# Four small moves in a fused attention and two-layer kernel: an addition to ScalarE, a load issued earlier, a gate ahead of three roundings, a load in two parts

### Which function is being tuned?

```python
scores = scale * np.matmul(q, k.transpose(0, 1, 3, 2))      # q, k, v: (4, 8, 576, 64)
thresh = np.max(scores, axis=-1, keepdims=True) - tau
scores = np.where(scores >= thresh, scores, -1000000000.0)
attn = np.exp(scores - np.max(scores, axis=-1, keepdims=True))
attn = attn / (np.sum(attn, axis=-1, keepdims=True) + 1e-09)
x = np.matmul(attn, v)                                      # laid out as (2304, 512)

h = x @ w_in1;  g = h * np.tanh(softplus(h));          x = g @ w_out1   # w_in: (512, 2048)
h = x @ w_in2;  g = h * np.clip(h + 3.0, 0.0, 6.0) / 6; out = g @ w_out2
```

### What does the change do?

Four things. ScalarE, with an activation of Relu with a bias of 1e-9, writes the totals of all pairs but the last. The first load of raw input weights is issued behind the values of the pair before the last, ahead of two stores, eight loads and the last values. In the last quad of each layer 2 round ScalarE runs the gate of the quad before ahead of three roundings of `g`. The loads of output weights inside the downward part are issued as two at slot 36 and two at slot 44.

```diff
@@ load_prep_out
-            def load_prep_out(layer, u):
+            def load_prep_out(layer, u, rows=(0, 1)):
                 unit = QUADS * layer + u
                 after(sp, prep_out_stored, 32 * unit)
-                for o in range(2):
+                for o in rows:
@@ SyncE, end of the attention
             load_values(ITS - 1, 0)
+            load_raw(0, 0)
             store_prep_high(0, ITS - 2)
             store_prep_low(0, ITS - 2)
             load_prep_in(0, ITS - 1)
             load_prep_out(0, ITS - 1)
             load_values(ITS - 1, 1)
-            load_raw(0, 0)
@@ SyncE, downward part
-                    if unit + 1 < LATE_UNITS and s == 36:
-                        load_prep_out(*late_unit(unit + 1))
+                    if unit + 1 < LATE_UNITS and s in (36, 44):
+                        load_prep_out(*late_unit(unit + 1), ((36, 44).index(s),))
@@ ScalarE, attention
+            def take_totals(pair, b):
+
+                act.wait_ge(probs_ready, (pair + 1) * PAIR_TILES)
+                after(act, recips_ready, pair - 1)
+                nc.scalar.activation(totals[:, b, :], sums[:, b, :], ACT.Relu, bias=least_sum[:, :], scale=1.0).then_inc(totals_ready, 1)
...
                 if even(i) and t >= PAIR_TILES:
+                    if i == 0 and pair >= 0:
+                        take_totals(pair, pair % 2)
@@ ScalarE, upward part
                     if q + 1 < QUADS:
                         round_w(r, q + 1, 0)
-                    else:
+                    elif not layer_of(r):
                         for s in range(3):
                             round_g(r, s)
                     if q > 0:
                         gate(r, q - 1, B21)
+                    if q + 1 == QUADS and layer_of(r):
+                        for s in range(3):
+                            round_g(r, s)
@@ VectorE
             def take_recips(pair, b):
-                dve.wait_ge(probs_ready, (pair + 1) * PAIR_TILES)
-                nc.vector.tensor_scalar(totals[:, b, :], sums[:, b, :], 1e-9, None, ALU.add).then_inc(totals_ready, 1)
+                if pair == PAIRS - 1:
+                    dve.wait_ge(probs_ready, (pair + 1) * PAIR_TILES)
+                    nc.vector.tensor_scalar(totals[:, b, :], sums[:, b, :], 1e-9, None, ALU.add).then_inc(totals_ready, 1)
                 dve.wait_ge(totals_ready, pair + 1)
```

More of the change, by code:

```diff
@@ L110, in attention_and_layers @@
     half_one = place("half_one", [P, 1])
+    least_sum = place("least_sum", [P, 1])
     neg_max = place("neg_max", [P, 3])
@@ L781, in _ @@
             pe.wait_ge(ident_ready, 1)
-            pe.wait_ge(cleared, HEADS_IT + 2)
+            pe.wait_ge(cleared, HEADS_IT + 3)
             for s in range(TILES_IT):
@@ L903, in _ @@
             nc.scalar.preload_act_table_set("exp_and_others")
-            act.wait_ge(cleared, HEADS_IT + 2)
+            act.wait_ge(cleared, HEADS_IT + 3)
             def round_k(k):
@@ L1148, in _ @@
             nc.vector.memset(half_one[:, :], 0.5).then_inc(cleared, 1)
+            nc.vector.memset(least_sum[:, :], 1e-9).then_inc(cleared, 1)
             dve.wait_ge(tau_loaded, 16)
@@ L1453, in _ @@
             pool.wait_ge(tau_ready, 2)
-            pool.wait_ge(cleared, HEADS_IT + 2)
+            pool.wait_ge(cleared, HEADS_IT + 3)
             def split_head(k):
```

### Where does the old version spend its time?

The page is one execution under the profiler, slowest core; times in us unless marked ns, Lnnn a source line. Parts: engine busy times, 40 slices in busy tenths (PEclk is TensorE's granted clock), DMA queues, the critical chain, the costliest instruction groups (busy, mean ns, idle before and its releaser), DMA issues.

```text
span 1017.2 us, 20176 instructions
## 1 busy us (share of the span) xinstructions
PE 996.9 (98%) x6984; PEld 932.1 (92%) x6984; DVE 867.3 (85%) x1694; ACT 626.5 (62%) x1145; POOL 504.1 (50%) x512
## 2 busy tenths in 40 slices
PE   5999999999999999999999999999999999999998
PEld 4777778777779999999999999999999999999998
DVE  7999999998966999789997999777996789967884
ACT  5777777778764666466655576456564556645543
POOL 6877678678856810486008820376005740077200
PEclk9999999999999999999999999999999999999999
DMA  6599999899855999499986899444795358753765
GB/s 183 161 249 266 256 251 276 234 267 257 235 170 174 287 319 384 153 286 325 319 303 209 285 304 372 159 151 165 259 312 161 111 199 299 237 161 109 242 240 161
DMA packets 146083, 241.45 MB, mean 237 GB/s; under 512 B 11072, under 2 KB 79168, under 8 KB 145984
## 3 DMA queue, kind: packets, MB, share of 16 engines
q1 hardware_dynamic: 145984, 240.17, 73.6%
HBM read 164.76 MB, written 50.59 MB: 212 GB/s over the span
## 4 chain that ended last, share of the span: by engine, by line
PE 62%; DVE 6%; ACT 5%; issue 3%; DMA 2%; SPq 1%; DVEq 0%; ACTq 0%
PE banks L817 7%; PE banks L818 7%; PE banks L819 7%; PE banks L854 6%; PE banks L853 6%; PE banks L852 6%; PE banks L860 5%; PE banks L861 5%; PE banks L862 5%; ACT relu L1052 3%; PE banks L732 2%; PE banks L673 2%; PE banks L694 2%; DMA ring<-w_out_mix 1%; DVE first_kept L1258 1%
## 5 line engine op out<-in xcount | busy, mean ns | idle before, releaser
L1563 POOL TENSOR_TENSOR ring<-raw,ring 128x256 fp32r<-128x256 f32 x336 | 282.0, 875 | 375.4 <-ACT ring L1017 375.4
L817 PE MATMUL banks<-x_high,ring 128*128 128x384 f32 x672 | 225.8, 336 | 0.6 <-DVE first_kept L1258 0.6
L819 PE MATMUL banks<-x_high,ring 128*128 128x384 f32 x672 | 224.7, 334 | 0.0
L818 PE MATMUL banks<-x_low,ring 128*128 128x384 f32 x672 | 224.6, 334 | 0.0
L854 PE MATMUL banks<-ring,g_low 128*128 128x256 f32 x504 | 142.6, 283 | 0.0
L853 PE MATMUL banks<-ring,g_high 128*128 128x256 f32 x504 | 142.6, 283 | 0.0
L852 PE MATMUL banks<-ring,g_high 128*128 128x256 f32 x504 | 142.6, 283 | 0.0
L950 ACT ACTIVATE exps<-banks,neg_max 128x576 f32<-128x576 f32 x144 | 107.0, 744 | 36.8 <-DVE neg_max L1204 35.9
L817 PEld LDWEIGHTS banks<-x_high,ring 128*128 128x128 f32 x672 | 126.1, 188 | 3.3 <-issue 1.7
L1178 DVE SCALAR_TENSOR_TENSOR probs<-banks,thresh,exps 128x576 f32<-128x576 f32 x144 | 117.2, 814 | 11.2 <-ACT exps L950 4.9
L818 PEld LDWEIGHTS banks<-x_low,ring 128*128 128x128 f32 x672 | 126.2, 188 | 0.0
(11 more groups left out here) (115 smaller groups left out, 2127.0 us busy)
## 6 DMA issues: line engine op xcount, KB each, us to landing
ring<-w_out_mix SPq DMA_DIRECT2D x168, 512.0 KB, 4.9
raw<-w_in_mix SPq DMA_DIRECT2D x48, 896.0 KB, 5.9
w_in_mix<-prep_in SPq DMA_DIRECT2D x18, 896.0 KB, 6.3
w_out_mix<-prep_high SPq DMA_DIRECT2D x16, 896.0 KB, 4.8
w_out_mix<-prep_low SPq DMA_DIRECT2D x16, 896.0 KB, 6.8
prep_in<-w_in SPq DMA_DIRECT2D x64, 128.0 KB, 3.1
prep_out<-w_out SPq DMA_DIRECT2D x64, 128.0 KB, 2.6
k_high<-k_two_high SPq DMA_DIRECT2D x56, 144.0 KB, 3.1
```

The lines of the kernel that those rows point to most:

```text
L817: nc.tensor.matmul(dst, w[:, 0, cols], high, start=(t == 0 and m < 4), stop=False, skip_group_check=True)
L818: nc.tensor.matmul(dst, w[:, 0, cols], low, start=False, stop=False, skip_group_check=True)
L819: mm = nc.tensor.matmul(dst, w[:, 1, cols], high, start=False, stop=(t == KH - 1), skip_group_check=True)
L1563: nc.gpsimd.tensor_tensor(ring_slot(slot)[:, 1, :], raw[q % 2][:, m, :], f32(ring_slot(slot)[:, 0, :]), ALU.subtract).then_inc(w_low_ready, 1)
```

### How fast was the old version?

| | before |
|---|---|
| median of 3 runs | 1020.76 us (1019.26 to 1021.08) |
| the profiled execution | 1019.16 us, its span 1017.2 us |
| TensorE busy | 996.9 us (98%) |
| VectorE busy | 867.3 us (85%) |
| ScalarE busy | 626.5 us (62%) |
| GpSimd busy | 504.1 us (50%) |
| moved by DMA | 241.45 MB, 237 GB/s on average |
| granted TensorE clock | full in all 40 slices |

### Did it help?

The kernel needs nearly the same time, 0.46% less.

The changed kernel takes 1015.34 us in the median against 1020.25 us for the kernel before, run on the same chip. The ratio is 0.9954, with a 95% interval of 0.9942 to 0.9965, which is 3.6 to 5.9 us off. One of the six runs of the changed kernel took 3423 us; it counts as disturbed, and the ratio leaves it out. The direction was as forecast.

A forecast was written before the change was run, and what follows sets the result against it. TensorE was taken as the limit almost everywhere, busy 98% of the span, so only its remaining waits could be won: 1.8 + 1.1 + 0.1 + 0.2 = 3.2 us off 1020.76 us, predicting 1017.5 us, range 1015.6 to 1019.6 us.

The forecast's parts named there:

- Adding the least sums on ScalarE takes 0.16 us off VectorE once a pair, about 0.1 us in all.: In attention's pairs: the addition leaves VectorE, but VectorE and ScalarE already idle there, so about 0.1 us in all.
- The early raw load gives 1.8 us.: At the end of attention: raw weights issued at about 273 land before ScalarE asks, shortening TensorE's 2.1 us wait; 1.8 us.
- The gate ahead of three roundings gives 0.36 us three times, 1.1 us.: Last quad of layer 2 rounds: gate first ends VectorE's late additions and TensorE's 0.36 us delay, three times; 1.1 us.
- Two parts of the output weights give 0.2 us.: Output weight loads in the downward part: splitting wins at most the one 0.4 us wait on the ring; taken as 0.2 us.
- Slower if Relu loads a table.: Between attention's exponentials: 1.3 us table loads, twice for each of 15 pairs, perhaps 25 us reaching TensorE; 1045 us; slower 0.05.

### Why was the prediction too small?

**The measured gain has one main cause: two chains of work ended at the same place, and the change shortened both.** Around 290 us, at the end of attention, ScalarE's first rounding of raw weights stands ahead of a copy that TensorE needs. It starts when both the computing and the raw load have arrived. On the side of computing, VectorE's small addition waited for GpSimd up to 2.43 us at a time, 9.6 us in sum, and made the pairs late. In the profile of the kernel before all 11 additions over 0.2 us ended 0.03 us after an instruction of GpSimd's. On the other side, the raw load was issued last of a long row of transfers. Measured against the kernel before:

| | raw load late | raw load early |
|---|---|---|
| addition on VectorE | 1 | 0.9996 (0.9983 to 1.0009) |
| addition on ScalarE | 1.0031 (1.0017 to 1.0046) | 0.9957 (0.9939 to 0.9975) |

Neither part alone gained anything that can be measured, and the addition alone cost 3.2 us; together they gave 4.4 us by the ratio, of 4.7 us for the whole change, which stands at 0.9954 (0.9942 to 0.9965).

Part of the gain is the clock. With the addition alone on ScalarE, TensorE waited 4.68 us for the raw weights at this place, where it had waited 2.08 us, and the granted clock was 0.57 over 294 to 298 us. All 12 runs of that kernel have a mean clock of 0.998 or less, which is what such a stretch gives. So have 14 of 49 runs of the kernel before, and none of 43 runs of kernels with the early raw load. Against those runs of the kernel before that kept the clock (median 1020.21 us), the two parts together (1017.47 us) gain 2.7 us and not 4.1 us. Only two profiles show the stretch itself, those of the two kernels with the shorter addition and the late raw load; for the other runs it is inferred from the mean.

Step by step:

- *"Adding the least sums on ScalarE takes 0.16 us off VectorE once a pair, about 0.1 us in all."* This is the step that failed, a term of the sum that was far too small: with the raw load early the addition was worth 1.3 us by one pair of kernels and 4.0 us by another, and with the raw load late it cost 3.2 us. The 0.16 us was read from one pair, and it was the shortest of sixteen; the mean was 0.76 us and the longest 2.43 us. Idle time of VectorE behind it could not absorb that. With the addition elsewhere TensorE no longer waits for the scaled block (0.99 us in one place). In the profiles before and after, the attention up to 290 us is 1.9 us shorter. This is one pair of profiles, and they scatter: over all eight, TensorE's arrival at 289 us against the kernel before is -1.9, -0.6, -0.6 and +1.0 us with the addition on ScalarE, and 0, +2.1 and +2.9 us with the old form on VectorE, 2.2 us apart in the mean; the form with an accumulator gave 0.0 us. That it was waiting is settled by the kernel before with the addition left in its place on VectorE but in a form that also writes an accumulator: 152 to 164 ns at all 16 pairs, where the old form took 161 to 2431 ns. The Trainium skill, on the page SBUF — State Buffer, section "Who interferes with whom", says that VectorE's `tensor_scalar`, except for the form that also writes its accumulator, can take the port pair that it shares with GpSimd, and that whoever comes second is held until the first is done. The trace agrees: the addition of 2.43 us ended 0.03 us after GpSimd's instruction of 4.02 us.
- *The early raw load gives 1.8 us.* At its place it gave 1.90 us in the profiles before and after. But this was counted as if the computing always came as early as in the one profile read: with the raw load early alone, the median moved by 0.3 us only. In its profile the wait at this place was gone, but the computing arrived 2.1 us later than in the kernel before. It was 2.2 us late already at 270 us, ahead of the moved load, so this is scatter between executions.
- *The gate ahead of three roundings gives 0.36 us three times, 1.1 us.* Right in size in the profiles: 0.43, 0.39 and 0.40 us, 1.2 us in sum. The same three steps stand in the two other profiles of kernels with this gate, and in none of the five without it. No run changed it alone, and the medians are too coarse for it.
- *Two parts of the output weights give 0.2 us.* Not seen. With the split undone the ratio was 0.9960 (0.9942 to 0.9977) and that of the changed kernel 0.9954 (0.9942 to 0.9965), so neither a gain nor a loss can be told.
- *Slower if Relu loads a table.* It loads none; the changed kernel has the same two loads of 1.3 us. (The time for this case was 1045 us; 1020.76 plus 25 is 1045.8.)

Apart from the addition the two large terms came near in the profiles, 1.9 us at the raw load and 1.2 us at the gates. But the raw load's term came only together with the shorter addition, which the forecast did not see.

The layers also lost some time that the forecast did not have: about 1.2 us by the profiles, 0.5 us on the ring's transfers and 0.68 us at the start of the last round, in two places, at one of which the profile has TensorE waiting for GpSimd's part of the weights. The 0.68 us appears in all four profiles with the addition on ScalarE and in none of the four others; why was not found.

Two things stay open. One is why the raw load was issued 2.4 us later with the addition alone on ScalarE. In the profile with the early raw load alone the transfers just ahead of it were 2.0 us later than in the kernel before as well, with no change up to there, so it may be the scatter of transfers. No run settles it. The other is how much the addition is worth once the raw load is early. From the early load alone to both it is 4.0 us (0.9996 to 0.9957); from the changed kernel with the addition put back to the changed kernel it is 1.3 us (0.9967 to 0.9954). The intervals of these ratios overlap so far that both hold the same value, and the waiting of the old form differs from run to run (additions of 12.2, 14.9 and 14.7 us in three profiles). That the two parts do not simply add up is clear of the intervals: 1.0031 times 0.9996 would be 1.0027 (1.0000 with the lower bound of each), and the interval of both together ends at 0.9975.

### What carries over to other kernels?

Read the shortest, the median and the longest of an instruction before its cost is taken from one row: a VectorE instruction whose time swings from 0.16 to 2.4 us and, whenever it is long, ends just after one of GpSimd's is waiting, though the profile counts it as busy. Where two chains meet, ask of each part of a change what the other chain would show if this one were shorter; a part that gains nothing or costs alone may be half of the gain of a pair. And a change of form on the same engine (here an accumulator nobody reads) can do what a move to another engine does.

### What did the runs show of the hardware?

- A `tensor_scalar` on 128x9 float32 elements in SBUF took 161 to 2786 ns beside a busy GpSimd; with an accumulator output it took 152 to 164 ns, the reciprocal on the same nine elements 202 to 218 ns, and the 144 `tensor_scalar` on one element each 205 ns in the mean and at most 219 ns. The Trainium skill, on the page Vector Engine (DVE) Microarchitecture Reference, section 5.1, lets an odd count take the two-port mode where source and destination have the same size; the nine elements here waited, which agrees.
- TensorE's longer idle time cost more than itself: after a wait of 4.68 us the granted clock over the next 4 us was 0.57 of 2.4 GHz, and matmuls fell another 1.5 us behind; after the wait of 2.08 us in the kernel before it stayed at 1.00. By the mean clock of each run, 14 of 49 runs of the kernel before, 22 of 24 with a shorter addition and the raw load late, and 0 of 43 with the raw load early lost this much.
- Shorter computing did not bring the transfers forward. With the addition alone on ScalarE, TensorE was ahead by 2.7 us at 211 us, and the raw load was issued 2.4 us later than before (288.44 and 286.06). In four of the five profiles with a shorter addition TensorE also waited for values that had not landed: 1.3 us in sum with the addition alone on ScalarE, 1.0 us in the form with an accumulator, 1.2 us with both parts, 2.7 us in the changed kernel without the split. The changed kernel's own profile has none of it, nor has the kernel before.
